# Keys' blocks of all chunk pairs but the first loaded through GpSimd's queue, W_tok transposed on VectorE, the lead first and another order of the loop's steps

## The edit

Keys' blocks get their own semaphores, and all pairs but the first are issued by GpSimd, which also takes over the stores of the first mixer's rows of batches 0 to 2 from ScalarE. W_tok is loaded with its 32 by 32 blocks exchanged and transposed by VectorE in place. For batch 0 the lead runs ahead of the flag (and is redone on the general path), the last gate sum stands within it, and half of w1's low part is made later. The gate sums take rows of 64 tokens. `FRONT` is empty; its steps stand under the last dns and in the second stage's first batch. In the loop G of a chunk moves behind qk, and K ahead of y. Buffers of the second stage are laid out again.

```diff
-    if _c == 0:
-        ATTENTION += [("qk", _c)] + _l + _k + [("A", _c)] + _f + _n + _t
-    else:
-        ATTENTION += [("qk", _c)] + _l + _y + [("A", _c)] + _f + _k + _n + _t
+    _g1 = [("G", _c + 1)] * (0 < _c < C - 1)
+    ATTENTION += [("qk", _c)] + _g1 + _l + _k + _y + [("A", _c)] + _f + _n + _t
...
-GATE_EXP = {("A", 4): [1], ("y", 4): [2, 3]}
-GATE_SUM = {("y", 4): [1], ("A", 5): [2], ("y", 5): [3]}
+GATE_EXP = {("A", 4): [1], ("y", 4): [2], ("y", 5): [3]}
+GATE_SUM = {("y", 4): [1], ("A", 5): [2]}
...
+FIRST_LEAD = [("h", 0), ("w1", 0), ("h", 1), ("sum", 3), ("w1", 1), ("v", 0), ("v", 1), ("most", 0), ("t", 0), ("v", 2),
+              ("w1", 2), ("t", 1), ("t", 2)]
+W1_LATER = {("up", 0, n): n for n in range(3)}
...
-W_MIX = [[("w", _w, _k, _half) for _k in range(C) for _half in range(2)] for _w in range(2)]
...
+W_UNDER = [("th", 0)]
+W_UNDER += [("wt", 0, k) for k in range(C)] + [("wh", 0, k) for k in range(C)] + [("wt", 1, k) for k in range(C)]
+FRONT_AT = [[], [("X", 0)], [("X", 1)], [("H", 0), ("wh", 1, 0)], [("H", 1), ("S", 0)], [("X", 2)], [("Z", 0), ("S", 1)],
+            [("H", 2)], []]
+FRONT_UNDER = [s for steps in FRONT_AT for s in steps]
+FRONT = []
+EARLY = 3
...
-        under = spread(DN[1][:-2], FRONT_UNDER, cost) + DN[1][-2:]
-        return [(0, s) for s in UP0 + DN[0] + UP1 + under]
+        under = [x for n, s in enumerate(DN[1]) for x in [s] + FRONT_AT[n]]
+        return [(0, s) for s in UP0 + spread(DN[0] + UP1, W_UNDER, PE_NS) + under]
...
-                load_blocks(a, c, k, qk_blk[:, NP:2 * NP, :, :], s_qkb)
...
+            for n, src in enumerate((w_tok_r, w_tok_i)):
+                for kk in range(C):
+                    for i in range(4):
+                        cols = slice(kk * P + 32 * i, kk * P + 32 * i + 32)
+                        sp.dma_start(tok_raw[n][32 * i:32 * i + 32, kk, :].rearrange("r (j c) -> r j c", c=32),
+                                     src[:, cols].rearrange("(j r) c -> r j c", r=32)).then_inc(s_tok[n], 16)
...
+            def load_k_pair(a, c):
+                if pair(a, c) >= 2:
+                    pool.wait_ge(dve_kt, 2 * (pair(a, c) - 1))
+                load_blocks(pool, a, c, k_dram, qk_blk[:, NP:2 * NP, :, :], s_kb)
+
+            load_k_pair(1, 2)
             first(0)
...
+            for b in range(B - 1):
+                load_k_pair(b + 1, 4)
+                for tile in range(C):
+                    step = ("dn", tile // TI, tile % TI, 2)
+                    pool.wait_ge(dve_m, NM * b + M_INDEX[step] + 1 + M_FREE)
+                    pool.dma_start(x2_dram[bass.ds(b, 1), tile * P:(tile + 1) * P, :]
+                                   .rearrange("a s d -> s a d"), u_tile[:, tile:tile + 1, :]
+                                   ).then_inc(s_x2[tile], 16)
+                    if tile == TI - 1:
+                        if b < B - 2:
+                            load_k_pair(b + 2, 0)
+                            load_k_pair(b + 2, 2)
+                        first(b + 1)
...
+                if kind == "wt":
+                    dve.wait_ge(s_tok[w], 16 * 4 * C)
+                    dve.transpose(tok_raw[w][:, k, :], tok_raw[w][:, k, :]).then_inc(dve_wt, 1)
+                else:
+                    dve.wait_ge(act_tw, C * w + k + 1)
+                    dve.tensor_tensor(wtl[w][:, k, :], tok_raw[w][:, k, :], wth(w, k).bitcast(FP32), ALU.subtract
+                                      ).then_inc(dve_w, 1)
```

More of the change, by code:

```diff
@@ L20 @@
 FF = 4 * DM
-RT = 8
-RP = S // RT
+RT = 64
+RP = H * S // RT
 C = S // P
+RC = H * C
 KD = DM // P
@@ L193, in later, with second @@
     return not isinstance(batch, int) or batch > 0
-def second(last):
+def second(last, begins=False):
     out = []
@@ L202, in second @@
         if k < C - 1:
+            if begins and k == 0:
+                out += ahead("X") + [("wh", 1, 1), ("Z", 1), ("S", 2)] + mix[0:4] + ahead("H") + [("wh", 1, 2)]
+                out += mix[4:5] + ahead("Z", k + AHEAD - 1) + ahead("S") + mix[5:6]
+                continue
             out += ahead("X") + ahead("Z", k + AHEAD - 1) + mix[0:3] + ahead("H")
+            if begins:
+                out += [("wh", 1, k + 2)] if k + 2 < C else [("ch", 0)]
             out += mix[3:5] + ahead("S") + mix[5:6]
@@ L315, in program @@
         with two:
[L316 to L319, removed]
+            xa = sb("xa", [P, C, DM], FP32, two)
+            xth = sb("xth", [P, NXS, KD, P], F32R, two)
+            xtl = sb("xtl", [P, NXS, KD, P], F32R, two)
+            turn = sb("turn", [P, DM], FP32, two)
+            angle = sb("angle", [P, NXS, DM], FP32, two)
+            fold = sb("fold", [P, DM], FP32, two)
@@ L322, in program @@
+            sincos = [sb(f"sincos{n}", [P, 2, DM], FP32, two) for n in range(2)]
+            zf = sb("zf", [P, NXS, 2, DM], FP32, two)
+            wth1_first = sb("wth1_first", [P, S], F32R, two)
+            wth1_rest = sb("wth1_rest", [P, C - 1, S], F32R, two)
+            zh_late = sb("zh_late", [P, C - EARLY, 2, DM], F32R, two)
+            zl_late = sb("zl_late", [P, C - EARLY, 2, DM], F32R, two)
+            out_t = sb("out_t", [P, NXS, DM], FP32, two)
             with ExitStack() as raw:
@@ L323, in program @@
                 tok_raw = [sb(f"tok_raw{n}", [P, C, S], FP32, raw) for n in range(2)]
+            wtl = [sb(f"wtl{n}", [P, C, S], F32R, two) for n in range(2)]
+            wth0 = sb("wth0", [P, C, S], F32R, two)
+            thh = sb("thh", [P, KD, DM], F32R, two)
+            with ExitStack() as raw:
                 theta_raw = sb("theta_raw", [P, KD, DM], FP32, raw)
-            zh = sb("zh", [P, C, 2, DM], F32R, two)
-            zl = sb("zl", [P, C, 2, DM], F32R, two)
-            turn = sb("turn", [P, DM], FP32, two)
@@ L338, in program @@
[L338 to L342, removed]
+            thl = sb("thl", [P, KD, DM], F32R, two)
+            gap = sb("gap", [P, DM], FP32, two)
+            xr = sb("xr", [P, C, DM], FP32, two)
+            with ExitStack() as raw:
+                ch_raw = sb("ch_raw", [P, KD, DM], FP32, raw)
@@ L343, in program, with wth @@
+            chl = sb("chl", [P, KD, DM], F32R, two)
+            gap2 = sb("gap2", [P, DM], FP32, two)
+            zh_early = sb("zh_early", [P, EARLY, 2, DM], F32R, two)
+            zl_early = sb("zl_early", [P, EARLY, 2, DM], F32R, two)
+            chh = sb("chh", [P, KD, DM], F32R, two)
             u2th = sb("u2th", [P, NXS, KD, P], F32R, two)
             u2tl = sb("u2tl", [P, NXS, KD, P], F32R, two)
+        def wth(w, k):
+            if w == 0:
+                return wth0[:, k, :]
+            return wth1_rest[:, k - 1, :] if k else wth1_first[:, :]
@@ L404, in program @@
         s_x2 = [sem(f"x2_stored{n}") for n in range(C)]
+        s_x2_last = [sem(f"x2_last_stored{n}") for n in range(C)]
         s_gate = [sem(f"gate_loaded{n}") for n in range(1, B)]
@@ L431, in program, with load_blocks @@
         M_FREE = MB
+        UPS_DONE = NM * (B - 1) + M_INDEX[UP1[-1]] + 1
         O_FREE = C
+        def load_blocks(queue, a, c, src, dst, loaded):
+            half = pair(a, c) % 2
+            for i in range(4):
+                wide = 32 if i % 2 == 0 else D - 32
+                for p in range(NP):
+                    rows = src[a, 2 * p + i // 2, c * P:(c + 2) * P, 32 * (i % 2):32 * (i % 2) + wide]
+                    queue.dma_start(dst[32 * i:32 * i + 32, p, 8 * half:8 * half + 8, 0:wide],
+                                 rows.rearrange("(j r) d -> r j d", r=32)).then_inc(loaded[half], 16)
         block = ctx.enter_context(nc.Block())
@@ L464, in load_qkv @@
                 load_v(0, c)
[L466 to L474, removed]
             def load_f_pair(a, c):
@@ L617, in _ @@
                                    ).then_inc(s_const, 1)
+            pool.wait_ge(pe_r, r_done(0, "k", C - 1))
+            for n, (blk, value) in enumerate(((f_blk, 60.0), (qk_blk, 0.0))):
+                for i in (1, 3):
+                    pool.memset(blk[32 * i:32 * i + 32, :, :, D - 32:32], value).then_inc(pool_pads, 1)
+                    pool.wait_ge(pool_pads, 2 * n + (i + 1) // 2)
             pool.wait_ge(s_gate[2], 16)
@@ L626, in _ @@
                 pool.tensor_copy(w1h[:, n, :], w1_raw[:, n, :]).then_inc(pool_w1h, 1)
+            for n in range(3):
+                pool.wait_ge(s_w2[n], 16)
+                for k in range(n * KF // 3, (n + 1) * KF // 3):
+                    pool.tensor_copy(w2h[:, k, :], w2_raw[:, k, :]).then_inc(pool_wh, 1)
+                    pool.wait_ge(pool_wh, k + 1)
+                    pool.tensor_tensor(w2l[:, k, :], w2_raw[:, k, :], w2h[:, k, :].bitcast(FP32), ALU.subtract
+                                       ).then_inc(pool_w, 1)
             pool.wait_ge(dve_flag, 1)
@@ L801, in _ @@
                 for a in GATE_EXP.get(step, []):
-                    if a == 3:
+                    gate_exp_of(a)
+                    if a == 2:
                         act.wait_ge(s_v3, 48)
```

(120 more changed lines are left out.)

215 lines of the change are left out of this document (106 added, 109 removed).

## The computation

```python
f = 1.0 / (1.0 + np.exp(-f_logit))
for t in range(S):                                    # S = 768
    state = f[:, :, t, :, None] * state + np.einsum('bhd,bhe->bhde', k[:, :, t], v[:, :, t])
    y[:, :, t] = np.einsum('bhd,bhde->bhe', q[:, :, t], state)
# x: y with heads side by side, (4, 768, 384)
h = x.transpose(0, 2, 1) @ U @ V                      # rank 32
u = x + h.transpose(0, 2, 1)
x = u + np.maximum(u @ w_ch1, 0.0) @ w_ch2            # 384 -> 1536 -> 384
theta = x @ w_theta
y = np.einsum('ts,bsd->btd', w_tok_r, x * np.cos(theta)) + np.einsum('ts,bsd->btd', w_tok_i, x * np.sin(theta))
u = x + y
out = u + np.maximum(u @ w_ch, 0.0)
```

## The kernel as it stood

| | us |
|---|---|
| median of 3 runs | 739.44 (737.55 to 742.14) |
| the profiled execution | 742.8 |
| its span | 741.1 |
| PE busy | 697.0 (94%) |
| DVE busy | 416.2 (56%) |
| ACT busy | 299.2 (40%) |
| POOL busy | 129.0 (17%) |
| mean granted TensorE clock | 0.977 |

### Profiler output for the unedited kernel

The page is one execution under the profiler, slowest core; times in us unless marked ns, Lnnn a source line. Parts: engine busy times, 40 slices in busy tenths (PEclk is TensorE's granted clock), DMA queues, the critical chain, the costliest instruction groups (busy, mean ns, idle before and its releaser), DMA issues.

```text
span 741.1 us, 13343 instructions
## 1 busy us (share of the span) xinstructions
PE 697.0 (94%) x5418; PEld 666.6 (90%) x5418; DVE 416.2 (56%) x694; ACT 299.2 (40%) x482; POOL 129.0 (17%) x121
## 2 busy tenths in 40 slices
PE   4785999889999999999999999979999999999998
PEld 3663889879999989999989999969999999999998
DVE  5885568583665864567743403564464465456325
ACT  5772374542455534445621303372333332333211
POOL 1008900000000000000000000035433442443430
PEclk9996899899999999999999999999999999999999
DMA  6797445435304445223100640030013104003001
GB/s 138 162 222 236 63 67 78 67 53 77 55 2 76 68 57 87 38 39 67 26 2 33 231 151 3 18 132 22 22 44 118 33 9 151 22 12 113 17 1 64
DMA packets 181726, 53.20 MB, mean 72 GB/s; under 512 B 163760, under 2 KB 179120, under 8 KB 181664
## 3 DMA queue, kind: packets, MB, share of 16 engines
q1 hardware_dynamic: 177632, 45.26, 29.0%
q10 hardware_dynamic: 3456, 4.72, 1.8%
q0 software_dynamic: 576, 2.36, 0.9%
HBM read 42.86 MB, written 9.44 MB: 71 GB/s over the span
## 4 chain that ended last, share of the span: by engine, by line
PE 69%; DVE 16%; ACT 8%; issue 3%; DMA 2%; POOL 1%; SPq 1%; ACTq 0%; POOLq 0%; DVEq 0%
PE bank L1149 17%; PE bank L1151 17%; PE bank L1150 17%; PE ring_both L1193 3%; DVE qkd L909 2%; DVE qkd L915 2%; PE ring_both L1333 2%; DMA gate_raw<-in_f_logit_dram 2%; DVE hl L982 2%; PE ring_both L1149 2%; PE ring_both L1151 2%; PE ring_both L1150 2%; DVE qkd L899 2%; ACT L702 2%; DVE gains L889 1%
## 5 line engine op out<-in xcount | busy, mean ns | idle before, releaser
L669 POOL TENSOR_TENSOR zf<-xa,sincos 128x384 f32<-128x384 f32 x48 | 49.2, 1048 | 506.8 <-PE bank L1151 396.8
L1149 PE MATMUL bank<-uth,w1h 128*128 128x384 f32 x288 | 101.6, 353 | 2.0 <-DVE utl L970 1.3
L1149 PE MATMUL bank<-w2h,hh 128*128 128x384 f32 x288 | 100.1, 347 | 0.0
L1149 PE MATMUL bank<-zh,wth 128*128 128x384 f32 x288 | 100.0, 347 | 0.0
L1150 PE MATMUL bank<-utl,w1h 128*128 128x384 f32 x288 | 99.1, 344 | 0.0
L1151 PE MATMUL bank<-uth,w1l 128*128 128x384 f32 x288 | 98.8, 343 | 0.0
L1150 PE MATMUL bank<-w2l,hh 128*128 128x384 f32 x288 | 97.1, 337 | 0.0
L1151 PE MATMUL bank<-w2h,hl 128*128 128x384 f32 x288 | 97.1, 337 | 0.0
L1151 PE MATMUL bank<-zh,wtl 128*128 128x384 f32 x288 | 97.0, 337 | 0.0
L1150 PE MATMUL bank<-zl,wth 128*128 128x384 f32 x288 | 96.7, 336 | 0.0
L745 ACT ACTIVATE hh<-bank 128x384 fp32r<-128x384 f32 x96 | 46.2, 488 | 117.3 <-PE bank L1151 114.4
(11 more groups left out here) (141 smaller groups left out, 1270.4 us busy)
## 6 DMA issues: line engine op xcount, KB each, us to landing
v_in<-in_v_dram SPq DMA_DIRECT2D x24, 192.0 KB, 3.0
x_spill<-u_tile ACTq DMA_DIRECT2D x24, 192.0 KB, 2.3
xa<-x_spill SPq DMA_DIRECT2D x24, 192.0 KB, 3.4
xr<-x_spill SPq DMA_DIRECT2D x24, 192.0 KB, 3.2
out_dram<-out_t SPq DMA_DIRECT2D x24, 192.0 KB, 2.0
gate_raw<-in_f_logit_dram SPq DMA_DIRECT2D x3, 1152.0 KB, 9.1
w_raw<-in_moe_w_ch_dram SPq DMA_DIRECT2D x3, 768.0 KB, 15.7
f_blk<-in_f_logit_dram SPq DMA_DIRECT2D x72, 32.0 KB, 2.1
```

The costliest lines, as they stand in the source:

```text
L669: ins = pool.tensor_tensor(zf[:, k % 2, i, :], xa[:, k % C, :], sincos[k % 2][:, i, :], ALU.mult)
L1149: pe.matmul(out_ap, wh, xh, start=start, stop=False)
```

## Measured

The edit saved 2.4% of the run time.

| | before | after |
|---|---|---|
| median, us | 739.46 (4 runs, 737.55 to 742.14) | 721.66 (4 runs, 720.60 to 722.86) |
| ratio to before | | 0.9757, 95% interval [0.9723, 0.9791] |
| the profiled execution, us | 742.8 | 722.86 |
| its span, us | 741.1 | 721.1 |

A forecast was written before the change was run, and what follows sets the result against it. TensorE, busy for 697.0 of the 741.1 us, was taken to bound the kernel. Seam, start, attention order and loop charge summed as 739.4 - 13.5 - 5.5 - 1 + 6 = 725.4 us; predicted 725 us, 8 chances in 10 for 711 to 744 us.

The forecast's parts named there:

- The seam: Between the stages: VectorE transposing W_tok leaves some 2 us of the 11.4 us gap; 13.5 us gained in all.
- the transposes of W_tok: Under the first stage's products: 36 transposes taken off TensorE, about 0.11 us each, give 4 us.
- The start: Ahead of the first up product: lead before the flag gives 4.6 us, halved w1 differences about 1 us; 5.5 us gained.
- half the w1 differences: At the start: halving the w1 differences gives about 1 us more.
- The loop: Batches of the first stage: keys' issues on GpSimd overrun the room ahead of the lead; 6 us lost.
- I charge 6 us: In the loop: sixteen issues overrun the room by 2 to 7.6 us in two of three batches; 6 us lost.
- 10 us of room: In the loop: from the transpose ending at 162.67 to the lead's first product at 172.71, room for GpSimd's issues.
- The price of 0.75 us: In the loop: issuing one load took GpSimd 0.75 us, so sixteen for one pair take 12 us.
- The prediction's strongest counter-case: In the loop: 2 us an issue makes x_ready 22 us late in two batches, 44 us lost, about 763 us; no own chance.
- The loop's order: In the loop: the reordered attention steps gain 1 us.

## Looking back

### Why the prediction was right, and which of its steps missed

The forecast was 725 us with 711 to 744 us, and the kernel took 721.66 us, 17.8 us less than before. The main cause of the outcome is that TensorE, which is busy for 94% of the span and bounds the kernel, lost work and idle time at the seam between the two stages and at the start: of the 20.0 us between the two profiled spans, 10.4 us lie around the seam and 5.2 us at the start. Point by point:

- **The seam.** Foretold: 13.5 us, from 9.5 us of the 11.4 us between the last addition of the first stage and the first mixing product, and 4 us for the transposes of W_tok under the products ahead of it. The place was right, the term too large (measured 10.4 us), and the mechanism only part of it: the prediction put the whole gap down to the transposes. The gap itself gave more than foretold (11.4 us became -0.7), but the last batch ahead of it gave only 1.5 us, since three more of the front's steps moved under it, and the stretch behind it became 3.2 us longer, which the sum had no term for. With three of the front's steps put back behind the last addition, and W_tok still on VectorE, the kernel took 726.29 us, 4.6 us more: sine, product and low part on ScalarE and GpSimd left TensorE idle for 5.06 us there. So the places of the steps, which the prediction did not name, are 4.5 us of the 10.4; the remaining 5.9 us go with the transposes, and that share is a difference of traces and was not undone by itself.
- **The start.** Foretold: 5.5 us, from 4.6 us for the lead ahead of the flag and 1 us for half the w1 differences. Measured: 5.2 us from the last x_tile to the first up product (16.9 to 11.7 us). With the old order of lead and flag put back alone the kernel took 725.28 us, 3.6 us more (3.1 us by the ratios to the kernel before, as it ran on another chip). The 5.2 us are made of 2.6 us of order, 1.7 us by which the hand-over from the flag to the lead through GpSimd was longer, and 1.0 us by which the lead's 24 matmuls were longer, at a granted clock of 0.50 behind TensorE's waits (2.15 us, and 1.18 us at 1.00). The last of these was not in the sum. The term of 1 us for the w1 differences does not show: from the end of the lead's matmuls to the first up product it was 9.7 us with whole and with halved differences.
- **The loop.** This is the step that failed: "I charge 6 us" for sixteen issues of 0.75 to 1.1 us on GpSimd against 10 us of room ahead of the lead, which waits for a semaphore, x_ready, that GpSimd raises behind them. An issue took 0.585 us, so sixteen took 9.4 us (155.88 to 165.27) and ended 0.4 us ahead of the lead at 165.64; TensorE did not wait, and the charge was zero. The room is just used up: in two of the edited kernels (flag ahead of the lead, old order of the loop) TensorE waited 0.28 us for x_ready there. The price of 0.75 us was that of another transfer, a wide load of weights, and no row stood behind the 1.1 us. The mechanism was right, though: with the queries' sixteen issues added to GpSimd the kernel took 739.05 us, 16 to 17 us more; TensorE waited 13.9 us for x_ready in two leads, and nearly the whole gain was gone. The prediction's strongest counter-case, 2 us an issue and 763 us in all, had the right place and the wrong price.
- **What the sum left out.** The keys' new queue had no gain in it. With the keys' blocks alone back on SyncE the kernel took 726.75 us, 5.1 us more (3.6 us by the profiled spans), and VectorE waited 7.3 us for blocks of keys and gates; the kernel before had no such wait. The likely reading is that the change's other parts made the blocks due earlier and the second queue kept them from being late, so that most of this is no gain over the kernel before but a part of the others' gain that it protects. The new queue was not added to the kernel before by itself, so this is argued and not shown.
- **The loop's order.** Foretold: 1 us. The old order put back alone took 722.74 us, 1.1 us more, within what runs differ by; the two steady batches showed 0.45 us each, which repeats. Two things are left for the remaining 0.7 and 0.9 us of the steady batches, and were not parted: the keys' queue, and the stores that left ScalarE. Before, ScalarE waited 5.5 us in one batch for the additions ahead of the steps behind a store; afterwards no such wait is listed. That the stores gave it is argued, not shown.

The errors had opposite signs: the seam was 3 us too large, and the loop, foretold 5 us slower on balance, was 3.3 us faster. That the point was off by only 3.3 us is therefore in part luck; the range held the time with room to spare.

The 3.2 us given back behind the seam lie for the most part in its first 24 us; with 220.2 us to go both kernels have some 1287 matmuls left. They show in the windows of the kernel after, the first two lines, and of the kernel before, the third (stretch, its length, busy time and count of TensorE, its weight loads, VectorE, ScalarE and GpSimd, then the granted clock, the share of the DMA engines and GB/s):

```profile
485.00:490.00 5.00, 3.43 (x21) 3.11 (x19) 3.59 (x4) 2.27 (x5) 2.45 (x2) 1.00 0.70 246
490.00:500.00 10.00, 9.38 (x46) 9.35 (x47) 5.43 (x8) 3.52 (x6) 5.21 (x5) 0.83 0.08 21
...
500.00:505.00 5.00, 5.00 (x25) 5.00 (x23) 2.22 (x2) 1.76 (x3) 4.04 (x4) 0.74 0.00 0
```

TensorE waited 2.2 us, until 490.62, for the low part of the fifth transposed tile of x, and the granted clock, full until then, was 0.83 in the ten microseconds that followed. The lower clock is no loss of its own for the most part, as the kernel before had 0.74 in the five microseconds behind its seam: by these figures it cost about 1.7 us after and 1.3 us before, an estimate. The wait is what is new.

### What to carry to other kernels

Price a DMA issue by an issue of the same shape, then multiply by their number and lay the product against the room ahead of whatever stands behind them in that queue's program: sixteen issues of 0.585 us fit into 10 us, thirty-two cost 16 to 17 us over two leads. A queue that nobody waits for today can be the next limit once the start or the order makes its data due earlier, so a change of several parts is tested by undoing each in the changed kernel and not by adding it to the old one. Where a stage ends, count the chain of small operations on the other engines and not only TensorE's own work: 4.5 of the 10.4 us won at this seam came from starting that chain earlier. When a term rests on a matmul's length, look at the granted clock of that stretch: the first lead was 1 us longer at half the clock, which a count of instructions does not show.

### What the runs showed of the hardware

Issuing a strided load of 32 rows cost GpSimd 585 ns and never more than 612 ns in 128 issues, also while VectorE worked beside it; SyncE took 8.52 us for sixteen, 0.53 us each. From issue to landing the median was 2.5 to 2.6 us through GpSimd and 2.0 to 2.1 us through SyncE before. The Trainium skill (SBUF — State Buffer, Who interferes with whom) says that a transfer issued by GpSimd can starve while VectorE holds the port pair that the two share. In this kernel's loop no issue was slowed that way; whether other VectorE operations would slow them no run here shows.

The other direction does show. Two operations of VectorE on the angle read and write only SBUF, the clamp and the one in place ahead of it (`turn<-turn`). Each takes 0.36 us as its minimum. Of their 48 executions in the kernel after, 18 took 0.57 to 1.89 us, and of the 48 in the kernel before 15 took 0.76 to 1.69 us. Every one of these 33 started while a tensor operation of GpSimd was running and ended 0.20 to 0.25 us behind its end. Of the other 63 only two overlap with one at all: one began 0.03 us ahead of it, one 0.03 us before its end. Two such pairs from the timeline of the kernel after, VectorE and GpSimd:

```profile
483.52 1.17 DVE L1124 TENSOR_SCALAR turn<-turn 128x384 f32<-128x384 f32 x1
485.97 1.89 DVE L1134 TENSOR_SCALAR angle<-angle 128x384 f32<-128x384 f32 x1
```

```profile
482.48 1.98 POOL L729 TENSOR_TENSOR zf<-xa,sincos 128x384 f32<-128x384 f32 x2
485.42 2.22 POOL L739 TENSOR_TENSOR zl_early<-zf,zh_early 128x768 fp32r<-128x768 f32 x1 [0.96 <-ACT zh_early L849]
```

GpSimd's operations ended at 484.46 and 487.64 us, VectorE's at 484.69 and 487.86 us. The rule of the Trainium skill in the same section, that the shared pair is an exclusive lock, agrees with these rows. The second is the clamp of the fourth tile's angle; ScalarE stood idle for 2.61 us until it ended, and the copy of the fifth tile, for whose low part TensorE waited 2.2 us, comes behind the fourth tile's sine and cosine in ScalarE's order. The two operations were 0.8 and 1.5 us longer than their minimum, 2.3 us together (an estimate of what they added to the chain), which would be the whole of TensorE's wait; that it is the cause was not tried.
